# Turning every q and k in 32 by 32 blocks on VectorE, and two buffers each for q, k and local v

## What was changed

Q0, Q1, K0 and K1 are gone. Every pair of q and k is loaded in blocks, by four transfers of 72 KB with runs of 128 bytes where pairs 0 to 4 had two of 144 KB with runs of 256 bytes, and is turned by VectorE. q, k and local v get a second buffer and a semaphore for each buffer. SyncE takes its order from a list that is made from the list of steps: the loads of q and k of pair n wait until pair n-2 is turned, the load of local v of pair n waits for the products of pair n-2.

```diff
-UNITS = ("Q0", "Q1", "K0", "K1", "S0", "S1", "Sd", "PdT0", "PdT1", "PVd", "PT0", "PT1", "PV0", "PV1",
+UNITS = ("S0", "S1", "Sd", "PdT0", "PdT1", "PVd", "PT0", "PT1", "PV0", "PV1",
          "WT", "GP", "GS", "TR", "LG", "LS", "ELT", "SL")
 
-PARTS = {"Q": ("Q0", "Q1", "pool_Q"), "K": ("K0", "K1", "pool_K"), "PT": ("PT0", "PT1"), "PdT": ("PdT0", "PdT1")}
-BLOCK_PARTS = {"Q": ("Qt", "pool_Q"), "K": ("Kt", "pool_K")}
+PARTS = {"Q": ("Qt", "pool_Q"), "K": ("Kt", "pool_K"), "PT": ("PT0", "PT1"), "PdT": ("PdT0", "PdT1")}
...
+def load_steps(steps, pairs, pieces, w_pieces):
+    out = [("q", 0), ("k", 0), ("wo", 0), ("wo", 1), ("phi", 0), ("v4", 0)]
+    behind = {("Kt", 0): [("v", 0), ("wo", 2), ("wo", 3), ("w", 0)], ("S1", 1): [("v", 1), ("w", 1), ("wo", 4), ("wo", 5), ("wo", 6)],
+              ("PV1", 0): [("w", 2), ("wo", 7), ("wo", 8), ("wo", 9)], ("PV1", 1): [("w", 3), *[("wo", f) for f in range(10, pieces)]],
+              ("PV1", 2): [("w", n) for n in range(4, w_pieces)]}
+    for s in steps:
+        name, p = s
+        if name in ("Qt", "Kt") and p + 1 < pairs:
+            out.append((name[0].lower(), p + 1))
+        elif name == "PV1" and p + 2 < pairs:
+            out.append(("v", p + 2))
+        elif name == "pool_V" and p + 1 < pairs:
+            out.append(("v4", p + 1))
+        elif name == "HX":
+            out.append(s)
+        out += behind.get(s, [])
+    return out
...
-        q_raw = sb("q_raw", [P, NT * 2 * D], where=tokens)
-        k_raw = sb("k_raw", [P, NT * 2 * D], where=tokens)
-        qtok, ktok = [x[0:TT, :].rearrange("p (t h d) -> p t h d", t=NT, h=2) for x in (q_raw, k_raw)]
-        qblk, kblk = [x[:, 0:S] for x in (q_raw, k_raw)]
+        q_blk = sb("q_blk", [P, 2, S], where=tokens)
+        k_blk = sb("k_blk", [P, 2, S], where=tokens)
         qT = sb("qT", [P, S], where=tokens)
         kT = sb("kT", [P, S], where=tokens)
         prob = sb("prob", [P, 2, NQ, KW], where=tokens)
         mask = sb("mask", [P, KW], where=tokens)
         probT = sb("probT", [P, 2, NA * KW], where=tokens)
-        vloc = sb("vloc", [P, NA, 2, D], where=tokens)
+        vloc = sb("vloc", [P, 2, NA, 2, D], where=tokens)
...
-            src, dst, blk, s = {"q": (q, qtok, qblk, q_in), "k": (k, ktok, kblk, k_in)}[which]
+            src, dst, s = {"q": (q, q_blk, q_in), "k": (k, k_blk, k_in)}[which]
             b, p = divmod(g, HP)
-            if g >= IN_BLOCKS:
-
-                for h in range(2):
-                    for e in range(D // TB):
-                        sp.dma_start(blk[h * D + e * TB:h * D + (e + 1) * TB, :].rearrange("r (j n) -> r j n", n=TB),
-                                     src[b][2 * p + h].rearrange("(j r) d -> r j d", r=TB)[:, :, e * TB:(e + 1) * TB]).then_inc(s, 16)
-                return
+            s = s[g % 2]
             for h in range(2):
-                sp.dma_start(dst[:, :, h, :], src[b][2 * p + h].rearrange("(t p) d -> p t d", p=TT)).then_inc(s, 16)
+                for e in range(D // TB):
+                    rows = slice(h * D + e * TB, h * D + (e + 1) * TB)
+                    sp.dma_start(dst[rows, g % 2, :].rearrange("r (j n) -> r j n", n=TB),
+                                 src[b][2 * p + h].rearrange("(j r) d -> r j d", r=TB)[:, :, e * TB:(e + 1) * TB]).then_inc(s, 16)
 
         def load_v_local(sp, g):
             b, p = divmod(g, HP)
@@ -537,7 +546,7 @@
                 for h in range(2):
...
-            if name == "Q1" and arg + 1 < PAIRS:
-                wait_unit(sp, s)
-                load_pair_qk(sp, arg + 1, "q")
-            elif name == "K1" and arg + 1 < PAIRS:
-                wait_unit(sp, s)
-                load_pair_qk(sp, arg + 1, "k")
-            elif name == "Qt" and arg + 1 < PAIRS:
-                sp.wait_ge(q_turned, arg - IN_BLOCKS + 1)
-                load_pair_qk(sp, arg + 1, "q")
-            elif name == "Kt" and arg + 1 < PAIRS:
-                sp.wait_ge(k_turned, arg - IN_BLOCKS + 1)
-                load_pair_qk(sp, arg + 1, "k")
-            elif name == "PV1" and arg + 1 < PAIRS:
-                wait_unit(sp, s)
-                load_v_local(sp, arg + 1)
-            elif name == "pool_V" and arg + 1 < PAIRS:
-                sp.wait_ge(vd_done, arg + 1)
-                load_v_pooled(sp, arg + 1)
-
+            if name in ("q", "k"):
+
+                wait(sp, (q_turned, k_turned)[name == "k"], arg - 1)
+                load_pair_qk(sp, arg, name)
+            elif name == "v":
+                if arg >= 2:
+                    wait_unit(sp, ("PV1", arg - 2))
+                load_v_local(sp, arg)
+            elif name == "v4":
+                wait(sp, vd_done, arg)
+                load_v_pooled(sp, arg)
+            elif name == "phi":
+                sp.dma_start(phi_sb[:, :, :], phi.rearrange("(k p) s -> p k s", p=P)).then_inc(phi_in, 16)
+            elif name == "w":
+                load_pieces(sp, range(arg, arg + 1))
+            elif name == "wo":
+                load_wo_piece(sp, arg)
 
 
         def pool_step(gp, s):
             name, arg = s
             if name in ("pool_Q", "pool_K"):
...
-            if name in ("Q0", "Q1"):
-                wait_unit(act, s)
-                wait(act, q_pooled, arg)
-                t0, t1 = TOKEN_TILES[int(name[1])]
-                copy(qT[:, t0 * TT:t1 * TT], ub[:, 0:(t1 - t0) * TT]).then_inc(free, 1)
-            elif name in ("K0", "K1"):
-                wait_unit(act, s)
-                wait(act, k_pooled, arg)
-                t0, t1 = TOKEN_TILES[int(name[1])]
-                copy(kT[:, t0 * TT:t1 * TT], ub[:, 0:(t1 - t0) * TT]).then_inc(free, 1)
-            elif name == "ex":
+            if name == "ex":
                 act.wait_ge(sub_done, arg + 1)
                 nc.scalar.activation(prob[:, arg % 2, :, :], prob[:, arg % 2, :, :], ACT.Exp, scale=SCALE)\
                     .then_inc(exp_done, 1)
@@ -797,13 +791,13 @@
                                             mx[:, :].unsqueeze(2).to_broadcast([P, NQ, KW]),
                                             ALU.subtract).then_inc(sub_done, 1)
             elif name in ("Qt", "Kt"):
-                dst, blk, arrived, pooled, turned = {"Qt": (qT, qblk, q_in, q_pooled, q_turned),
-                                                     "Kt": (kT, kblk, k_in, k_pooled, k_turned)}[name]
-                dve.wait_ge(arrived, 32 * IN_BLOCKS + 64 * (arg - IN_BLOCKS + 1))
+                dst, blk, arrived, pooled, turned = {"Qt": (qT, q_blk, q_in, q_pooled, q_turned),
+                                                     "Kt": (kT, k_blk, k_in, k_pooled, k_turned)}[name]
+                dve.wait_ge(arrived[arg % 2], 64 * (arg // 2 + 1))
                 wait(dve, pooled, arg)
                 if arg > 0:
-                    wait_unit(dve, ("S1", arg - 1))
-                nc.vector.transpose(dst[:, :], blk).then_inc(turned, 1)
+                    wait_unit(dve, max(("S1", arg - 1), ("Sd", arg - 1), key=lambda u: at[u][0]))
+                nc.vector.transpose(dst[:, :], blk[:, arg % 2, :]).then_inc(turned, 1)
             elif name == "mxd":
...
-            if name in ("Q0", "Q1", "K0", "K1"):
-                tok, arrived = (qtok, q_in) if name[0] == "Q" else (ktok, k_in)
-                u = int(name[1])
-                if u == 0:
-                    pe.wait_ge(arrived, 32 * (arg + 1))
-                t0, t1 = TOKEN_TILES[u]
-                for t in range(t0, t1):
-                    last = nc.tensor.transpose(ub[:, (t - t0) * TT:(t - t0 + 1) * TT],
-                                               tok[:, t, :, :].rearrange("p h d -> p (h d)"), ident[0:TT, 0:TT])
-                last.then_inc(unit_ready, 1)
-            elif name in ("S0", "S1"):
-                if arg >= IN_BLOCKS:
-                    pe.wait_ge(q_turned, arg - IN_BLOCKS + 1)
-                    pe.wait_ge(k_turned, arg - IN_BLOCKS + 1)
+            if name in ("S0", "S1"):
+                pe.wait_ge(q_turned, arg + 1)
...
-                pe.wait_ge(v_in, 16 * V_DMAS * (arg + 1))
+                pe.wait_ge(v_in[arg % 2], 16 * V_DMAS * (arg // 2 + 1))
...
-            load_pair_qk(sp, 0, "q")
-            load_pair_qk(sp, 0, "k")
-            for f in range(2):
-                load_wo_piece(sp, f)
-            sp.dma_start(phi_sb[:, :, :], phi.rearrange("(k p) s -> p k s", p=P)).then_inc(phi_in, 16)
-            load_v_pooled(sp, 0)
-
-            for s in head:
-                sync_step(sp, s)
-                if s == ("K1", 0):
-                    load_v_local(sp, 0)
-                    for f in range(2, 4):
-                        load_wo_piece(sp, f)
-                    load_pieces(sp, range(0, 1))
-                elif s == ("S1", 1):
-                    load_pieces(sp, range(1, 2))
-                    for f in range(4, 7):
-                        load_wo_piece(sp, f)
-                elif s == ("PV1", 0):
-                    load_pieces(sp, range(2, 3))
-                    for f in range(7, 10):
```

(56 more changed lines are left out.)

## The computation

```python
# attention: q, k, v are (4, 8, 576, 64) float32
def sm_attn(qq, kk, vv):
    s = scale * np.matmul(qq, kk.transpose(0, 1, 3, 2))
    a = np.exp(s - np.max(s, axis=-1, keepdims=True))
    return np.matmul(a / (np.sum(a, axis=-1, keepdims=True) + 1e-09), vv)
q_d, k_d, v_d = (x.reshape(B, H, S // 4, 4, D).mean(axis=3) for x in (q, k, v))
out_up = np.repeat(sm_attn(q_d, k_d, v_d), 4, axis=2)
scores = np.where(np.abs(pos[:, None] - pos[None, :]) < 4, scale * q @ k.T, -1e9)
attn_out = out_up + softmax(scores) @ v          # the local part: a band of 7 keys
# gated feed-forward: 2304 tokens, 512 -> 1536 -> 512
x = (sigmoid(x @ w_gate) * (x @ w_val)) @ w_out
# soft mixture of 8 experts with 4 slots each
logits = x @ phi
slot_input = softmax(logits, over tokens).T @ x
slot_out[e] = np.maximum(slot_input[e] @ w1[e], 0) @ w2[e]
return softmax(logits, over slots) @ slot_out
```

## The kernel as it stood

| | before |
|---|---|
| median time of three executions | 546.6 us |
| profiled execution: its time, and its span | 548.62 us, 546.8 us |
| mean granted TensorE clock | 0.961 |
| TensorE busy | 509.4 us (93%) |
| VectorE busy | 236.4 us (43%) |
| ScalarE busy | 176.1 us (32%) |
| GpSimd busy | 96.8 us (18%) |
| DMA packets, of these under 512 B | 112755, 87360 |
| bytes moved | 71.06 MB |

### Its profile

How to read it: one execution, slowest core, us unless ns; L and a number is a source line. 1 busy time by engine, 2 the same in 40 slices (tenths; PEclk the granted TensorE clock), 3 DMA queues, 4 the chain that set the end, 5 groups by cost and what they waited for, 6 DMA issues and landing times.

```text
span 546.8 us, 11387 instructions
## 1 busy us (share of the span) xinstructions
PE 509.4 (93%) x4638; PEld 380.2 (70%) x4638; DVE 236.4 (43%) x522; ACT 176.1 (32%) x454; POOL 96.8 (18%) x163
## 2 busy tenths in 40 slices
PE   5779696999999999999999999999999999999982
PEld 4657574877777787777777877877877788855431
DVE  3685566645457364546272637523123211141113
ACT  4665453323232332324142324222132221321022
POOL 6763202132122113212121212100000000000000
PEclk9895697999999999999999999999999999999998
DMA  9995972142122214213121320106007087599949
GB/s 183 246 215 139 226 205 44 47 92 43 47 44 53 38 47 91 46 35 55 48 36 41 57 50 2 25 1 231 0 1 291 18 308 282 212 395 397 399 163 345
DMA packets 112755, 71.06 MB, mean 130 GB/s; under 512 B 87360, under 2 KB 91968, under 8 KB 112704
## 3 DMA queue, kind: packets, MB, share of 16 engines
q1 hardware_dynamic: 112704, 70.34, 44.5%
HBM read 65.60 MB, written 4.72 MB: 129 GB/s over the span
## 4 chain that ended last, share of the span: by engine, by line
PE 82%; DVE 5%; DMA 5%; ACT 3%; issue 2%; SPq 1%; DVEq 0%; ACTq 0%
PE gateb L1062 27%; PE valb L1062 26%; PE unitb L1072 4%; DMA k_raw<-in_k_dram 3%; PE unitb L1162 3%; PE gateb L1181 3%; PE unitb L1086 2%; PE unitb L1111 2%; PE unitb L1013 2%; PE unitb L994 2%; PE unitb L968 2%; PE unitb L978 1%; DVE w_hl L856 1%; PE unitb L1000 1%; DVE outs L1230 1%
## 5 line engine op out<-in xcount | busy, mean ns | idle before, releaser
L1062 PE MATMUL gateb<-w_hl,xhl 128*128 128x512 f32 x648 | 163.2, 401 | 1.4 <-ACT xhl L666 1.4
L1062 PE MATMUL valb<-w_hl,xhl 128*128 128x512 f32 x648 | 164.4, 403 | 0.0
L1062 PEld LDWEIGHTS gateb<-w_hl,xhl 128*128 128x128 f32 x648 | 120.3, 190 | 33.3 <-issue 7.7
L1062 PEld LDWEIGHTS valb<-w_hl,xhl 128*128 128x128 f32 x648 | 119.7, 190 | 26.0 <-issue 1.4
L868 DVE SCALAR_TENSOR_TENSOR hid<-hid,valb 128x512 f32<-128x512 f32 x54 | 36.9, 684 | 109.9 <-PE valb L1062 109.9
L737 ACT ACTIVATE hid<-gateb 128x512 f32<-128x512 f32 x54 | 32.2, 596 | 157.3 <-PE gateb L1062 157.3
L1072 PE MATMUL unitb<-ident,hid 128*128 128x128 f32 x216 | 32.6, 275 | 4.9 <-DVE hid L868 4.9
L1072 PEld LDWEIGHTS unitb<-ident,hid 128*128 128x128 f32 x216 | 26.7, 141 | 12.4 <-issue 6.1
L666 ACT ACTIVATE hT<-unitb 128x512 f32<-128x512 f32 x54 | 31.8, 592 | 4.9 <-PE unitb L1072 4.9
L647 POOL TENSOR_TENSOR qd<-qT 128x144 f32<-128x144 f32 x16 | 7.5, 469 | 142.1 <-DVE qT L806 139.2
L655 POOL TENSOR_TENSOR vd<-v 72x256 f32<-72x256 f32 x16 | 12.6, 788 | 95.0 <-PE unitb L994 81.2
(11 more groups left out here) (174 smaller groups left out, 607.4 us busy)
## 6 DMA issues: line engine op xcount, KB each, us to landing
ew_low<-in_moe_w_dram SPq DMA_DIRECT2D x19, 1024.0 KB, 11.4
ew_high<-in_moe_w_dram SPq DMA_DIRECT2D x13, 1024.0 KB, 7.6
vloc<-in_v_dram SPq DMA_DIRECT2D x64, 80.0 KB, 2.6
v<-in_v_dram SPq DMA_DIRECT2D x16, 288.0 KB
out_dram<-outs SPq DMA_DIRECT2D x18, 256.0 KB, 3.0
q_raw<-in_q_dram SPq DMA_DIRECT2D x44, 72.0 KB, 2.3
k_raw<-in_k_dram SPq DMA_DIRECT2D x44, 72.0 KB, 2.3
xraw<-in_moe_w_out_dram SPq DMA_DIRECT2D x12, 256.0 KB, 4.8
```

Source lines behind the costliest of these rows:

```text
L1062: last = mm(bank[:, :], xhl[:, i % NX, x, kk, :], w_hl[:, c, m, w, kk, :], start=j == 0, stop=j == len(order) - 1)
```

## Measured

Run time went up by 2.0%.

The kernel became slower: 559.89 us median of four executions (558.02 to 560.13), against 547.86 us (four executions, 546.58 to 550.78) for the kernel before. The ratio is 1.0205, with a 95% interval of 1.0153 to 1.0256, which is 8 to 14 us.

A forecast was written before the change was run, and what follows sets the result against it. In the head, to about 66 us, changing waits between loads, TensorE and VectorE set the pace; the body only shifts. Gains of 7 us (v) and 3 us (turns) less 4 us made 6 us: 540.6 us, range 534 to 548 us.

The forecast's parts named there:

- The last local v (pair 3) is waited for, and with two buffers some 7 us of wait go: End of the head: v arrives at 63.25 us; two buffers start the first gate product near 59 instead of 66.08 us.
- VectorE, packets and issues cost some 4 us: In the head: some 4 us taken off the gains for VectorE's turns, doubled q and k packets and extra issues.
- 7.7 us of turns: VectorE in the head: ten added turns of 0.77 us, where it was busy 12.47 of 14 us (28 to 42 us).
- The DMA queues carry twice the packets for q and k, 3 to 5 us, and have slack after 42 us: Head: doubled packets estimated at 3 to 5 us, with queues at 0.93 from 28 to 42 us, 0.58 after.
- Eight issues instead of four before k is complete, about 2 us: First pair, in the head: eight issues instead of four before k is complete, costing about 2 us.
- The turns leave TensorE and ScalarE, 3 us: Head: q and k turns leave TensorE, some 2 us a pair, and their copies leave ScalarE; 3 us gained on the path.
- the rival: 28 to 42 us: VectorE's turns and doubled packets outweigh the v gain, giving 553 us; slower by over 1% had chance 0.12.

## Afterwards

### Why the prediction was wrong

The prediction was 540.6 us, faster by 6 us: 7 us of gain from the second buffer of local v, 3 us from taking the turns of q and k off TensorE, against 4 us for VectorE, packets and issues. Measured were 559.89 us against 547.86 us, ratio 1.0205 (1.0153 to 1.0256). The largest gain was not there to be had, and the costs were entered too low.

The main cause: the early part of the kernel, up to the first gate product (the first product of the feed-forward body), waits for its loads, and the change made the loads of the early q and k slower, with twice the issues and twice the packets of half the width. In the kernel before, with only these two things changed (four transfers instead of two for each early q and k, runs of 128 instead of 256 bytes, TensorE still turning them and one buffer each), the kernel took 554.28 us, ratio 1.0123 (1.0059 to 1.0188), so about 6.7 of the 11 us. Its TensorE waited 13.9 us for q, k, local v and w_out pieces in that part, against 7.5 us before. Twice the issues at unchanged packets gave 1.0043 (1.0011 to 1.0075), about 2.4 us; the narrow runs give the rest of the 6.7 us. With the whole change the first gate product moved from 66.08 to 78.07 us; TensorE was busy for 48.9 us until then, as before (48.3 us), and waited 29.2 us instead of 17.8 us.

- The last local v (pair 3) is waited for, and with two buffers some 7 us of wait go: this is the step that failed first. TensorE waited 0.4 us for that v. It landed at 63.25 us, but TensorE was busy with the pooled products of the same pair until 63.00 us, and those had waited for a copy on ScalarE. The chain of waits names the path that ended last; here another ended 0.4 us before it, and that is all that an earlier v can give. Nor was it the buffer that held v back: the products of pair 2 had freed it at about 52.6 us, and SyncE issued v at 58.11 us, behind eight issues of q and k of pair 5, which stood ahead of it in the list. With two buffers for v alone TensorE waited for no local v, and the kernel took 549.8 us, ratio 1.0026 (0.9987 to 1.0065). In its profiled execution, which was slower than most, the three later batches of w_out pieces were issued 3.4, 3.0 and 5.7 us later than before, with one more v of 2.6 us and more of issues ahead of each, and the first late weight piece at 65.11 instead of 60.74 us.
- VectorE, packets and issues cost some 4 us: this is the second step that failed. The prediction named 7.7 us of turns, 3 to 5 us of packets and 2 us of issues, and entered 4 us without saying what would hide the rest. Of these the turns showed no cost; issues and packets alone measured 6.7 us.
- The DMA queues carry twice the packets for q and k, 3 to 5 us, and have slack after 42 us: the engine time was sized about right. Two microseconds of q and k loads, from 3 to 5 us, give, as an estimate, 12.9 ns for a packet of 128 bytes and 18.0 ns for one of 256, so that a q or k of a pair costs the 16 engines 1.86 us instead of 1.30 us: 0.56 us more, 4.5 us for the eight of pairs 0 to 3, 5.6 us with pair 4. What failed was that slack absorbs them. SyncE issues one transfer in about half a microsecond, so 72 KB to an issue give about 148 GB/s, and single issues were held up for as long as 4.83 us, with every load behind them. The longest had been 3.81 us before.
- Eight issues instead of four before k is complete, about 2 us: this was counted for the first pair alone. It comes again with each pair: q and k of pairs 2 and 3 took 16.3 us of issue time instead of 8.8 us.
- The turns leave TensorE and ScalarE, 3 us: the turns did leave, 60 matmul instructions fewer. With blocks and VectorE's turns but one buffer each, TensorE was busy for 46.1 us up to the first gate product, 2.2 us less than before; with the whole change it was 48.9 us. It waited more in the head, and its granted clock there fell, from 0.92 to 0.66 between 28 and 42 us, where 0.50 is the lower level of 1.2 GHz. Four transposes of a w_out piece that had taken 0.64 us took 1.10 us behind a load that landed after 5.52 us. Work taken off an engine that waits for loads gave no time here.
- VectorE's turns, together with the packets, could lengthen the stretch from 28 to 42 us and give 553 us, the rival: the half on the packets came true, the half on VectorE did not. VectorE had 8.79 us of work from 28 to 42 us instead of 12.47 us. With early q and k in blocks and turned by VectorE, but one buffer each, the kernel took 555.12 us, ratio 1.016 (1.0091 to 1.023), against 1.0123 with as many transfers and packets and TensorE's turns. The intervals overlap, and the first gate products (72.74 and 73.16 us) are alike: no cost of VectorE's turns is shown.

One load is not the limit by itself. TensorE's waits for w_out pieces grew from 0.2 to 16.0 us, but 8.1 us of that is the start, where it has no turns to do and comes to the first piece 1.4 us later than before. In four runs of the whole change ScalarE's queue issued the w_out pieces (ratio 1.0203), the early q (1.0173), the late weight pieces (1.0204), or both kinds of pieces (1.0189). No one of them is clear of the change's own 1.0205. With the w_out pieces moved, no w_out piece after the first was waited for, yet the waits for turned q and k rose from 5.4 to 7.7 us, and the body then waited for a weight piece. With both kinds moved, the busy share of the DMA engines over the first 56 us was 0.98 instead of 0.83, and they moved 175 instead of 167 GB/s, where the kernel before had moved 195 GB/s with 0.86. The Trainium skill says on its page "DMA: Bandwidth & Descriptors", section "Issuing engines are not separate DMA queues", that loads started by different engines run on the same DMA engines, and that several issuers save only the time of issuing. These runs agree, in that none of them recovered the time.

The same page of the Trainium skill, section "Why small descriptors are slow (HBM only)", puts about three fixed cycles on each packet beside one cycle for 32 bytes. As an estimate from these cycles alone, 128 bytes would take 7 cycles and 256 bytes 11, so 1.27 times the time for the same bytes. The trace of the two kernels that differ only in the width of the runs gives 2 x 12.9 / 18.0 = 1.43 times, and this measurement is the one to go by.

Still open is how the remaining 4 to 5 us of the slowdown divide. The step from the blocks alone (1.016) to the whole change (1.0205) is not clear of the intervals, though the traces point to the order of loads with the second buffers: the first gate product moved from 72.74 to 78.07 us, and the third batch of w_out pieces from 39.50 to 44.23 us. No run has the second buffers and the new order without the blocks, except for local v. What exactly holds up a long issue is not shown either, nor whether the DMA engines or the held-up issues limit the runs with two queues.

### What to carry to other kernels

Before a wait for a load is counted as a gain of a second buffer, look at two rows besides the chain of waits: how long the engine that uses the load really stood idle for it (0.4 us here, where the chain showed 7 us of issues and transfer), and when the buffer came free against when the load was issued (52.6 and 58.11 us here). Where the load was late because of what stood ahead of it in the list, an earlier load pushes another one back. A layout that saves an engine a step but halves the run length of a load costs twice the issues and more DMA time per byte, which matters in stretches with a high DMA share; the same block loads of the later pairs, where the share is 0.3 and less, stand beside a TensorE that stays full. Count the issues of every repetition, not of the first.

### What the hardware showed that was not expected

- An issue took about 0.5 us of SyncE whether it carried 72 or 144 KB, and 288 or 576 packets, as long as it was not held up. Single issues of 576 packets were held up for 4.83 us with 128-byte packets and for 3.81 us with 256-byte packets.
- A packet of 128 bytes cost a DMA engine 12.9 ns, one of 256 bytes 18.0 ns, as worked out from share and rate over two microseconds.
- A second issuing engine raised the busy share of the DMA engines from 0.83 to 0.98 over 56 us, and the rate only from 167 to 175 GB/s.
